# Moving three constant loads and one w_in load in a DMA queue, and GpSimd's first w_out combinations ahead of three w_in splits

**Trace summary.** One profiled execution on the slowest core, in us unless ns is written; L12 is line 12 of the kernel. 1 busy time (PEld: TensorE's weight loads), 2 busy tenths in 40 slices (PEclk: granted clock), 3 DMA queues, 4 the chain that ended last, 5 costly groups with the idle time before them and its releaser, 6 DMA issues.

```text
span 583.0 us, 9300 instructions
## 1 busy us (share of the span) xinstructions
PE 572.9 (98%) x3415; PEld 487.8 (84%) x3415; DVE 359.6 (62%) x561; ACT 362.5 (62%) x645; POOL 261.5 (45%) x219
## 2 busy tenths in 40 slices
PE   8998989999999999999999999999999999999997
PEld 7887768888898999889999788888888888888886
DVE  4877576554747557877576867655555445555544
ACT  3545332433545455555455888887787877787874
POOL 0044786674000000000001678787677776676773
PEclk9999999999999999999999999999999999999999
DMA  9998396655888997567572920000100000100001
GB/s 188 223 234 174 96 349 251 261 218 221 318 326 303 349 314 292 205 212 261 195 245 82 362 107 1 1 1 0 73 0 0 1 0 0 73 1 2 0 1 72
DMA packets 70696, 87.59 MB, mean 150 GB/s; under 512 B 42112, under 2 KB 58752, under 8 KB 67584
## 3 DMA queue, kind: packets, MB, share of 16 engines
q1 hardware_dynamic: 58032, 83.92, 43.2%
q10 hardware_dynamic: 12624, 3.15, 3.0%
HBM read 62.42 MB, written 24.64 MB: 149 GB/s over the span
## 4 chain that ended last, share of the span: by engine, by line
PE 89%; POOL 4%; DMA 3%; SPq 2%; DVE 1%; ACT 1%; issue 0%; POOLq 0%; DVEq 0%
PE bank L1233 22%; PE bank L1120 14%; PE bank L1121 14%; PE bank L1122 14%; PE bank L1166 14%; PE bank L1143 6%; DMA staged<-in_moe_w_in 2%; PE bank L1056 1%; POOL w_in L985 1%; PE bank L1067 1%; DMA raw_k<-in_k 1%; PE bank L1107 1%; PE bank L1174 1%; POOL wc_odd L997 1%; POOL wc_even L997 1%; PE bank L1252 1%
## 5 line engine op out<-in xcount | busy, mean ns | idle before, releaser
L1018 POOL TENSOR_TENSOR upper<-upper,hsq 128x512 f32<-128x512 f32 x48 | 62.2, 1296 | 217.1 <-ACT upper L605 217.1
L1120 PE MATMUL bank<-x_hi,w_in 128*128 128x512 f32 (+1 forms) x384 | 150.5, 392 | 2.5 <-DVE bank L828 1.8
L1121 PE MATMUL bank<-x_lo,w_in 128*128 128x512 f32 (+1 forms) x384 | 149.8, 390 | 0.0
L1122 PE MATMUL bank<-x_hi,w_in 128*128 128x512 f32 (+1 forms) x384 | 149.5, 389 | 0.0
L1233 PE MATMUL bank<-w_out,g_hi 128*128 128x512 f32 x376 | 115.8, 389 | 0.0
L882 DVE SCALAR_TENSOR_TENSOR bank<-bank,guess 128x512 f32<-128x512 f32 (+1 forms) x48 | 33.0, 688 | 97.1 <-ACT guess L622 97.1
L1120 PEld LDWEIGHTS bank<-x_hi,w_in 128*128 128x128 f32 x384 | 72.2, 188 | 18.5 <-DVE bank L828 2.7
L1122 PEld LDWEIGHTS bank<-x_hi,w_in 128*128 128x128 f32 x384 | 72.1, 188 | 15.3
L1121 PEld LDWEIGHTS bank<-x_lo,w_in 128*128 128x128 f32 x384 | 72.3, 188 | 13.6
L1233 PEld LDWEIGHTS bank<-w_out,g_hi 128*128 128x128 f32 x376 | 70.6, 188 | 14.6
L1030 POOL TENSOR_TENSOR g_lo<-g,g_hi 128x512 fp32r<-128x512 f32 x47 | 63.4, 1348 | 28.1 <-ACT g_hi L568 28.1
(11 more groups left out here) (114 smaller groups left out, 910.3 us busy)
## 6 DMA issues: line engine op xcount, KB each, us to landing
wc_even<-kept_combinations SPq DMA_DIRECT2D x8, 1792.0 KB, 7.9
wc_odd<-kept_combinations SPq DMA_DIRECT2D x8, 1792.0 KB, 7.3
staged<-in_moe_w_in SPq DMA_DIRECT2D x32, 256.0 KB, 3.7
staged<-in_moe_w_out SPq DMA_DIRECT2D x32, 256.0 KB, 4.2
kept_combinations<-wc_even SPq DMA_DIRECT2D x4, 1792.0 KB, 6.3
kept_combinations<-wc_odd SPq DMA_DIRECT2D x4, 1792.0 KB, 5.8
kept_w<-w_out SPq DMA_DIRECT2D x13, 512.0 KB, 4.3
w_out<-kept_w SPq DMA_DIRECT2D x13, 512.0 KB, 5.6
```

What stands on the lines that cost most here:

```text
L1018: pool.tensor_tensor(upper[:, f % 2, :], upper[:, f % 2, :], hsq[:, :], ALU.mult).then_inc(p_half, 1)
L1120: nc.tensor.matmul(ps, hi, xh, start=kc == 0, stop=False)
L1121: nc.tensor.matmul(ps, hi, xl, start=False, stop=False)
L1122: last = nc.tensor.matmul(ps, lo, xh, start=False, stop=kc == KC - 1)
```

**Old kernel.**

| | before |
|---|---|
| median of 3 runs | 583.97 us (583.84 to 584.44) |
| profiled execution: time / span | 584.74 us / 583.0 us |
| TensorE matmul busy | 572.9 us, 98% of the span |
| VectorE busy | 359.6 us, 62% |
| ScalarE busy | 362.5 us, 62% |
| GpSimd busy | 261.5 us, 45% |
| alpha load, issue to landing | 4.1 us |

**Task.**

```
attention:  per token t:  state = gamma_h * state + k_t v_t^T ;  y_t = q_t . state / sqrt(64)
            q, k, v: 2 batches x 8 heads x 768 tokens x 64      ->  x: 1536 x 512
layer 1:    h = x @ w_in (512 x 2048);  g = max(h,0) + alpha*min(h,0);  x = g @ w_out (2048 x 512)
layer 2:    h = x @ w_in2;  g = (a0 + a1 h + a2 h^2 + a3 h^3) / (1 + |b0||h| + |b1| h^2 + 1e-6);
            out = g @ w_out2
```

**Patch.** In SyncE's queue the three constant loads move from behind the last v load to the loop step u = 5, the last v load and then block 5 of w_in go behind the loop, followed by block 6. On GpSimd the residues of the first w_out pair come after five splits in place of eight.

```diff
                 if u == UNITS - 1:
                     load_split(4)
-                    load_split(5)
                 load_v(u - 1)
-                if 6 <= u < 10:
+                if u == 5:
+                    sp.dma_start(alpha_sb[:, :], alpha.rearrange("(f p) -> p f", p=P),
+                                 allow_slow_non_contiguous=True).then_inc(consts_loaded, 16)
+                    sp.dma_start(a_sb[:, :], a.unsqueeze(0).to_broadcast([P, 4])).then_inc(consts_loaded, 16)
+                    sp.dma_start(b_sb[:, :], b.unsqueeze(0).to_broadcast([P, 2])).then_inc(consts_loaded, 16)
+                elif 6 <= u < 10:
                     load_split(u - 6)
                 elif u == 10:
                     load_raw(0)
+            load_v(UNITS - 1)
+            load_split(5)
             load_split(6)
-            load_v(UNITS - 1)
-
-            sp.dma_start(alpha_sb[:, :], alpha.rearrange("(f p) -> p f", p=P),
-                         allow_slow_non_contiguous=True).then_inc(consts_loaded, 16)
-            sp.dma_start(a_sb[:, :], a.unsqueeze(0).to_broadcast([P, 4])).then_inc(consts_loaded, 16)
-            sp.dma_start(b_sb[:, :], b.unsqueeze(0).to_broadcast([P, 2])).then_inc(consts_loaded, 16)
 
             for s in range(7, AHEAD):
                 load_split(s)
...
-            for s in range(AHEAD - 2):
+            for s in range(AHEAD - 5):
                 split(s)
             for i in range(5):
                 wc_lo(0, i)
-            for s in range(AHEAD - 2, AHEAD):
+            for s in range(AHEAD - 5, AHEAD):
                 split(s)
```

**Predicted.** TensorE was taken to bound the kernel, full from about 92 us. The sum was 583.97 + 2.3 (late w_out pair) - 0.5 (attention) = 585.8 us, with a range of 583.2 to 587.6.

**After the run.** Run time went up by 1.4%.

| | before | after |
|---|---|---|
| median of 5 runs each | 584.44 us | 592.17 us (591.0 to 592.74) |
| ratio, 95% interval | | 1.0135 (1.0121 to 1.0149) |
| profiled span | 583.0 us | 590.9 us |
| TensorE matmul busy | 572.9 us | 575.0 us |
| last outputs of attention start (TensorE) | 60.78 us | 64.21 us |

The change makes the kernel 1.35% slower, 7.7 us. TensorE is busy 2.1 us longer with the same 3415 matmuls, so part of the loss is slower matmuls and the rest is waiting.

A forecast was written before the change was run, and what follows sets the result against it.

The forecast's parts named there:

- +2.3 us for a late load of the second w_out pair: TensorE's stalls before its full stretch: the first grows by about 3.1 us, the second, 0.8 us, is absorbed; net +2.3 us.
- In attention two effects roughly cancel, -0.5 us: In attention, block 5 no longer loading beside the last keys gains, the constants' small packets delay earlier loads; -0.5 us in all.
- many small packets that delay earlier loads: In attention, the constants' many small packets now delay earlier loads; no size of its own was given.
- may return 0.7 us: In attention, block 5 no longer loads beside the last keys, which may return TensorE's 0.7 us and a little more.
- The w_out pair lands late, the first wait grows by 3.1 us: In SyncE's queue the next w_out pair lands near 72.3 against 69.17; TensorE's first 1.0 us stall grows by about 3.1 us.
- The second wait, 0.8 us, is absorbed: TensorE's second stall for VectorE's first-layer activation, 0.8 us, is absorbed when the first one grows.

**Why the prediction was wrong.**

The prediction said 585.8 us, slower by 1.4 to 1.8 us than before by two terms: +2.3 us for a late load of the second w_out pair, and -0.5 us for attention. Measured were 592.17 us, against 584.44. The direction held; the size did not, and 592.17 lies far above the stated 587.6.

**The main cause.** The loss of 7.9 us in the traces has two causes, each there without the other. (1) GpSimd's first w_out residues stand ahead of three w_in splits. That holds back the w_in loads that wait for those splits, and with them the load of the second w_out pair, which stands behind them in SyncE's queue. TensorE then waits 4.6 us where its waits were 1.8 in all, and runs the next product at half clock: +3.6 us for the longer wait, +2.0 for the half clock, -1.1 for a second wait that is gone, +4.5 us. With the constants put back alone, so with attention on time, the kernel still took 588.12 us against 583.95 and had a wait of 4.45 us. With GpSimd's order put back alone it took 586.34, with no such wait. (2) The constants, issued in mid-attention, hold SyncE's queue for 5.9 us, and attention ends 3.4 us later: 64.21 against 60.78 us. With the constants put back alone the last outputs of attention started at 60.39 us. The third part, the v load and block 5 in another order, took 583.39 us alone against 584.01, ratio 0.9993 (0.9981 to 1.0005): no difference that can be told.

**"In attention two effects roughly cancel, -0.5 us": the step that failed.** It is +3.4 us, and with that one term put right the prediction's own sum is 583.97 + 2.3 + 3.4 = 589.7 us, outside its range. The prediction counted the constants only as many small packets that delay earlier loads, gave that no number, and left out the queue that issues them. SyncE works its loads in order, and at this place it had 1.3 us to spare, from 19.19 to 20.49 us. The three issues took 2.25, 3.09 and 0.43 us, so the next q load went out at 25.39 us and not at 20.49. The small packets hardly slowed the loads beside them: the v load issued just ahead of the constants landed after 6.1 us (6.0 before), and the q load just behind them after 4.5 us (5.5 before). These loads were late because they were issued late. The DMA engines ran short of work behind that: from 22 to 26 us they moved 0.37 MB in place of 0.82 MB, and from 24 to 28 us their busy share was 0.45 in place of 1.05 (the profile's figure, which can pass 1), at 83 GB/s in place of 231. TensorE then waits for v, 2.6 us in three waits. With only a and b early the queue was 1.2 us late and attention 0.9 us; with all three early in the old kernel the queue was 4.6 us late and attention 3.9. So attention follows the queue's lateness, a part of it hidden.

The trace of the kernel before had the three issues, behind attention:

```profile
53.94 0.58 SPq L345 DMA_DIRECT2D alpha_sb<-in_moe_alpha  x1
54.56 2.06 SPq L347 DMA_DIRECT2D a_sb<-in_moe_a  x1
56.66 0.43 SPq L348 DMA_DIRECT2D b_sb<-in_moe_b  x1
```

They are 3.1 us in all, against 1.3 us to spare at the new place: by these rows alone an estimate of some 1.8 us lost in the queue was to be had. In mid-attention they took longer, 5.8 us, as w_in loads of 256 KB did too (2.0 to 3.6 us each from 26 to 42 us, 0.38 to 0.43 us in single issues after 70 us). Why an issue is longer there stays open, and with it how much of alpha's 2.25 us comes from its packets. The Trainium skill's page "DMA: Bandwidth & Descriptors", under "Rules for kernel authors", says that a load without a contiguous last dimension lowers to one descriptor per element. The trace agrees as far as it goes: alpha has 2048 elements, and SyncE's queue moved 2167 packets with only 0.03 MB from 22 to 26 us.

**Block 5 beside the last keys, which "may return 0.7 us": nothing measurable.** With the v load and block 5 reordered alone, the kernel lost the 0.7 us wait for scaled keys, but waits of 0.5 us for scaled queries and 1.5 us for the low parts of x stood in its place, and the last outputs started at 61.09 us against 60.78.

**"The w_out pair lands late, the first wait grows by 3.1 us": right, and a little small.** It grew by 3.6 us (1.02 to 4.59). The chain came as forecast: residues, splits 5 and 6, the load of block 7 behind split 5, the load of block 9 behind split 7, then the pair. With the constants put back alone, so without the delay of attention, it kept nearly to the forecast's times: split 5 ended at 62.4 us (forecast 62.6), the pair was issued at 67.8 (69.1) and landed at 71.6 (72.3). In the changed kernel two sizes erred against each other: block 7 landed 2.7 us after its issue and not 4.2, and the pair took 5.4 us and not 3.3. Moving the pair's load ahead of block 7's in SyncE's queue, with all else of the change kept, brought the kernel to 587.62 us and the longest such wait to 0.8 us, so it is this place in the queue that costs, not GpSimd's later arrival at the pair's residues.

**"The second wait, 0.8 us, is absorbed": right.** TensorE is 1.1 us less late past that point.

**Left out: the clock, 2.0 us.** The prediction priced the wait as idle time alone. After 4.6 us without a matmul, the granted clock stands at half, 1.2 GHz, and the next matmuls follow each other at 0.43 us in place of 0.23; the product takes 4.9 us where it took 2.9. Before, the wait of 1.02 us at the same place left the clock at 1.00. The fall shows in both kernels with the long wait (4.59 us, and 4.45 us with the constants put back); with GpSimd's order put back, with the pair loaded first, and with the constants alone moved, the waits were 0.8 us or none and the clock stayed at 1.00 here. The Trainium skill's page "TensorE: Matmul & The Clock Gate", Part 1, says that the clock has only these two levels, 1.2 and 2.4 GHz; the trace agrees, with stretches at 0.50 and at 1.00 and means between them only where a stretch holds both.

**Why the parts do not add.** The constants alone cost 1.3 us (585.29 against 583.95), though attention was 3.9 us late. In the old order they stood right in front of block 7's load, which was free to go at 54.9 us and went out at 57.14; with them gone it went out as soon as GpSimd's split 5 allowed, both waits vanished, and TensorE got back 2.4 us, the 1.8 us of waits and the slower starts behind them. In the changed kernel that load waits for GpSimd's split 5 anyway (split ended 66.2 us, load issued 66.21), so the constants' move brings nothing there and its full price shows.

**What to carry to other kernels.**

An in-order DMA queue has a time budget of its own: before a load is moved into a busy stretch, add up the lengths of the issues beside the queue's idle gaps, by their times and not by their bytes, since 11 KB of constants took as much queue time here as the next two blocks of 256 KB (5.8 and 5.6 us). Take the lengths from rows of that stretch, since the same issues were shorter elsewhere. When work on one engine is moved, follow every load that waits for it and then everything that stands behind that load in its queue. A wait on TensorE that grows from one microsecond to several is to be priced twice, as idle time and as the product behind it at half clock: here 2.0 us behind a wait of 4.6, and a clock that stayed full behind one of 1.0.

**What the runs showed of the hardware.**

- A broadcast of four floats to 128 partitions held SyncE's queue for 2.25 us in mid-attention with no constant ahead of it and for 3.09 us behind alpha; the broadcast of two floats right after it took 0.43 us both times. Why the one costs so much more than the other was not tried.
- The DMA engines ran short of work while the queue was busy with slow issues: 83 GB/s and a busy share of 0.45 from 24 to 28 us, beside 231 GB/s and 1.05 before. With only a and b early the same showed for a shorter time: 76 GB/s and 0.46 from 22 to 24 us, beside 220 GB/s and 1.23.
- A w_in load of 256 KB held SyncE's queue for 2.01 to 3.58 us in mid-attention and, as a single issue after 70 us, for 0.38 to 0.43 us, in the same kernel.
- VectorE's last sum of a w_out pair took 1.76 us at 77.82 us, while GpSimd worked, and 0.69 us at 86.33 us, where GpSimd was idle, both in the changed kernel.
